# High and low halves of the attention output taken straight from the sums' bank, without a float32 copy

**Trace summary.** The page is one execution under the profiler, slowest core; times in us unless marked ns, Lnnn a source line. Parts: engine busy times, 40 slices in busy tenths (PEclk is TensorE's granted clock), DMA queues, the critical chain, the costliest instruction groups (busy, mean ns, idle before and its releaser), DMA issues.

```text
span 718.0 us, 12506 instructions
## 1 busy us (share of the span) xinstructions
PE 699.3 (97%) x3988; PEld 603.2 (84%) x3988; DVE 404.4 (56%) x734; ACT 316.0 (44%) x614; POOL 393.8 (55%) x451
## 2 busy tenths in 40 slices
PE   6799999999999899999999999999999999999997
PEld 4666666676666599999999999989999999999996
DVE  5788998989998434522454444434452245444443
ACT  5777887887776311111343333431111134334332
POOL 4676877778675823414665545463341465554541
PEclk9899999999999999999999999999999999999999
DMA  8235334433512211102131222323111212112202
GB/s 230 83 98 146 106 92 130 136 93 101 149 41 102 77 66 46 30 36 70 56 89 58 58 64 80 105 78 140 44 34 31 76 49 86 58 58 70 76 15 88
DMA packets 25115, 58.30 MB, mean 81 GB/s; under 512 B 3476, under 2 KB 5524, under 8 KB 25096
## 3 DMA queue, kind: packets, MB, share of 16 engines
q1 hardware_dynamic: 23368, 54.92, 25.8%
q10 hardware_dynamic: 1728, 3.15, 1.2%
HBM read 51.40 MB, written 3.15 MB: 76 GB/s over the span
## 4 chain that ended last, share of the span: by engine, by line
PE 86%; DVE 8%; issue 4%; DMA 1%; ACT 1%; SPq 0%; DVEq 0%; POOL 0%
PE bank L912 22%; PE bank L914 22%; PE bank L913 22%; PE bank L851 7%; PE bank L837 6%; PE bank L868 4%; PE bank L871 3%; DVE pt L657 2%; DVE minus_max L699 2%; DVE k_mask L647 2%; PE bank L824 1%; DVE x_low L692 1%; DMA both_raw<-k_t 0%; DMA q_mask<-k_mask 0%; DVE row_sum_eps L672 0%
## 5 line engine op out<-in xcount | busy, mean ns | idle before, releaser
L350 POOL TENSOR_TENSOR gate_cell<-identity 1x1 f32<-1x1 f32 x145 | 28.7, 198 | 296.2 <-PE bank L914 236.5
L425 POOL TENSOR_TENSOR ring_low<-ring_raw,ring_high 128x512 fp32r<-128x512 f32 (+2 forms) x52 | 106.9, 2055 | 4.3
L493 ACT ACTIVATE weights<-bank,minus_max 128x768 f32<-128x768 f32 x96 | 86.6, 902 | 40.5 <-DVE minus_max L699 35.1
L699 DVE TENSOR_REDUCE minus_max<-bank 128x1 f32<-128x768 f32 x96 | 91.7, 955 | 20.9 <-PE bank L871 19.8
L390 POOL TENSOR_SCALAR weights<-weights,row_inv,row_uniform 128x768 f32<-128x768 f32 x96 | 97.2, 1019 | 0.0
L912 PE MATMUL bank<-x_high,ring_high 128*128 x288 | 96.3, 334 | 0.0
L914 PE MATMUL bank<-x_high,ring_low 128*128 x288 | 96.2, 334 | 0.0
L913 PE MATMUL bank<-x_low,ring_high 128*128 x288 | 96.2, 334 | 0.0
L837 PE MATMUL bank<-identity,weights 128*128 128x128 f32 x576 | 84.3, 280 | 5.5 <-DVE pt L657 3.9
L914 PE MATMUL bank<-y_high,ring_low 128*128 128x384 f32 x256 | 86.2, 337 | 0.0
L913 PE MATMUL bank<-y_low,ring_high 128*128 128x384 f32 x256 | 86.2, 337 | 0.0
(11 more groups left out here) (94 smaller groups left out, 1330.2 us busy)
## 6 DMA issues: line engine op xcount, KB each, us to landing
ring_raw<-w_up SPq DMA_DIRECT2D x12, 768.0 KB, 4.3
ring_raw<-w_in SPq DMA_DIRECT2D x32, 256.0 KB, 2.7
out_raw<-w_out SPq DMA_DIRECT2D x32, 256.0 KB, 2.6
q_raw<-q_t SPq DMA_DIRECT2D x16, 384.0 KB, 4.7
k_raw<-k_t SPq DMA_DIRECT2D x16, 384.0 KB, 5.6
both_raw<-q_t SPq DMA_DIRECT2D x16, 192.0 KB, 3.2
both_raw<-k_t SPq DMA_DIRECT2D x16, 192.0 KB, 3.4
v_raw<-v_r SPq DMA_DIRECT2D x16, 192.0 KB, 2.4
```

What stands on the lines that cost most here:

```text
L425: nc.gpsimd.tensor_tensor(ring_low[n][:, 0:cols], ring_raw[n][:, 0:cols], ring_high[n][:, 0:cols].bitcast(F32), ALU.subtract).then_inc(rin ...
L493: nc.scalar.activation(weights[:, i, :].rearrange("p (j k) -> p j k", j=2), bank[:, 2 * (i % 2):2 * (i % 2) + 2, 0:HALF], ACT.Exp, bias=mi ...
L699: nc.vector.tensor_reduce(minus_max[:, s:s + 1], bank[:, 2 * (i % 2):2 * (i % 2) + 2, 0:HALF], AX.XY, ALU.max, negate=True).then_inc(max_r ...
```

**Old kernel.**

| | us |
|---|---|
| median of 3 runs | 719.15 |
| profiled execution, its own time | 719.83 |
| its span in the profile | 718.0 |
| TensorE matmul busy | 699.3 (97%) |
| VectorE busy | 404.4 (56%) |
| ScalarE busy | 316.0 (44%) |
| GpSimd busy | 393.8 (55%) |

**Task.**

```python
mask = q_bucket[:, :, :, None] == k_bucket[:, :, None, :]
scores = np.where(mask, scale * np.matmul(q, k.transpose(0, 1, 3, 2)), -1000000000.0)
attn = np.exp(scores - np.max(scores, axis=-1, keepdims=True))
attn = attn / (np.sum(attn, axis=-1, keepdims=True) + 1e-09)
x = np.matmul(attn, v).transpose(0, 2, 1, 3).reshape(B * S, H * D)
h = np.maximum(np.maximum(x @ w1, x @ w2), x @ w3)
x = h @ w_out
h = x @ w_in
g = np.where(h >= 1, h, np.where(h <= -1, 0.0, (h + 1) ** 2 / 4))
out = g @ moe2_w_out
```

**Modification.**

`x_sum` and its semaphore `x_low_ready` are gone. ScalarE rounds the bank's 64x384 sums directly into `x_high`, at the start of the slot that follows the head's last product, before its copy of the transposes; VectorE then subtracts `x_high` from the same bank into `x_low`, where its copy into `x_sum` stood. The bank is free after the subtraction.

```diff
# scalar engine
-        def evict(pair, s, j, begun):
+        def round_x(pair, s, j):
             if j == 0:
                 act.wait_ge(attended, 2 * pair + (head + 1))
-                if begun >= 2 or head + 2 * begun >= 2:
-                    act.wait_ge(x_low_ready, pair + (1 if head % 2 == 0 else 0))
-            nc.scalar.activation(x_sum[own, j * HALF:(j + 1) * HALF], bank[held_in, 6 + head % 2, 0:HALF],
-                                 ACT.Copy).then_inc(evicted, 1)
-
-        def round_x(pair):
-            act.wait_ge(evicted, 4 * pair - 4)
-            high_of(x_high[:, bass.ds(pair - 2, 1), :].rearrange("p a q -> p (a q)"),
-                    x_sum[:, :]).then_inc(x_high_ready, 1)
+            at_x = (own, bass.ds(pair + head // 2, 1), slice(j * HALF, (j + 1) * HALF))
+            high_of(x_high[at_x].rearrange("p a q -> p (a q)"),
+                    bank[held_in, 6 + head % 2, 0:HALF]).then_inc(x_high_ready, 1)
         def slots(pair, begun, last):
             for s in range(SLOTS):
                 n, i = s // TILES, s % TILES
+                if i == 0 and SLOTS * begun + s >= LAG_OUT:
+                    for j in two:
+                        round_x(pair, s, j)
                 bringing = begun or s >= LAG_T
                 if bringing:
                     bring_first(pair, s, 2 * begun)
...
-                if begun >= 2 and s == 2:
-                    round_x(pair)
...
         for s in range(LAG_T):
+            if s == 0:
+                for j in two:
+                    round_x(PAIRS, 0, j)
             bring_first(PAIRS, s, 4)
-            if s < 2:
-                evict(PAIRS, 0, s, 2)
-        round_out(PAIRS - 2)
         for head in (1, 2):
             for j in two:
-                evict(PAIRS, head * TILES, j, 2)
-        round_out(PAIRS - 1)
+                round_x(PAIRS, head * TILES, j)
# vector engine
-        def evict(pair, s, j, begun):
+        def evict(pair, s, j):
-            if j == 0:
-                dve.wait_ge(attended, 2 * pair + (head + 1))
-                if begun >= 2 or head + 2 * begun >= 2:
-                    dve.wait_ge(x_low_ready, pair + (1 if head % 2 == 0 else 0))
-            nc.vector.tensor_copy(x_sum[own, j * HALF:(j + 1) * HALF],
-                                  bank[held_in, 6 + head % 2, 0:HALF]).then_inc(evicted, 1)
-
-        def split_low(pair):
-            at_x = (slice(None), bass.ds(pair - 2, 1), slice(None))
-            dve.wait_ge(x_high_ready, pair - 1)
-            nc.vector.tensor_tensor(x_low[at_x].rearrange("p a q -> p (a q)"), x_sum[:, :],
+            dve.wait_ge(x_high_ready, 4 * pair + (2 * head + j + 1))
+            at_x = (own, bass.ds(pair + head // 2, 1), slice(j * HALF, (j + 1) * HALF))
+            nc.vector.tensor_tensor(x_low[at_x].rearrange("p a q -> p (a q)"), bank[held_in, 6 + head % 2, 0:HALF],
                                     x_high[at_x].rearrange("p a q -> p (a q)").bitcast(F32),
-                                    ALU.subtract).then_inc(x_low_ready, 1)
+                                    ALU.subtract).then_inc(evicted, 1)
...
-                if begun >= 2 and s == TILES - 1:
-                    split_low(pair)
...
             bring_second(PAIRS, s, 4)
+            if s == 1:
+                for j in two:
+                    evict(PAIRS, 0, j)
...
-        for pair in (PAIRS - 2, PAIRS - 1):
-            dve.wait_ge(x_high_ready, pair + 1)
-            nc.vector.tensor_tensor(x_low[:, pair, :], x_sum[:, :], x_high[:, pair, :].bitcast(F32),
-                                    ALU.subtract).then_inc(x_low_ready, 1)
+        for head in (1, 2):
+            for j in two:
+                evict(PAIRS, head * TILES, j)
```

More of the change, by code:

```diff
@@ L122, in program @@
         *[(f"k_mask{i}", [P, S], F32R) for i in range(2)],
-        ("x_sum", [P, S], F32),
         *[(f"q_raw{i}", [P, S], F32) for i in range(2)],
@@ L158, in program @@
     k_main, k_mask = ([a[f"{n}{i}"] for i in two] for n in ("k_main", "k_mask"))
-    x_sum = a["x_sum"]
     q_raw, k_raw, v_raw, both_raw = ([a[f"{n}{i}"] for i in two] for n in ("q_raw", "k_raw", "v_raw", "both_raw"))
@@ L215, in program @@
     x_high_ready = sem("x_high_ready")
-    x_low_ready = sem("x_low_ready")
     ring_loaded = [sem(f"ring_loaded{i}") for i in two]
@@ L340, in _ @@
                     load_ring(w_in, c + n, c + (UP_CHUNKS + MID_CHUNKS + n), n)
-                    sp.wait_ge(x_low_ready, PAIRS + 2)
+                    sp.wait_ge(evicted, 2 * HEADS)
                     load_last(c + n, n)
@@ L545, in _ @@
         slots(PAIRS - 1, 2, True)
-        def round_out(pair):
-            act.wait_ge(evicted, 4 * pair + 4)
-            high_of(x_high[:, pair, :], x_sum[:, :]).then_inc(x_high_ready, 1)
         for s in range(LAG_T):
+            if s == 0:
+                for j in two:
+                    round_x(PAIRS, 0, j)
             bring_first(PAIRS, s, 4)
-            if s < 2:
-                evict(PAIRS, 0, s, 2)
-        round_out(PAIRS - 2)
         for head in (1, 2):
             for j in two:
-                evict(PAIRS, head * TILES, j, 2)
-        round_out(PAIRS - 1)
+                round_x(PAIRS, head * TILES, j)
         with act.Fori(0, BATCH) as b:
@@ L625, in _ @@
         nc.vector.memset(credit[:, 9:10], 0.0).then_inc(y_low_ready, 4)
-        nc.vector.memset(credit[:, 8:9], 0.0).then_inc(x_low_ready, 2)
         nc.vector.memset(credit[:, 5:6], 0.0).then_inc(dve_zeros, 1)
@@ L711, in slots @@
                     for j in two:
-                        evict(pair, s, j, begun)
+                        evict(pair, s, j)
                 if s % GROUP == 1 and (begun or s > 1):
```

**Estimate beforehand.** The prediction took TensorE to bound the attention stage. 9.4 us lost in twelve heads less 2.7 us gained in six pairs made about 6.5 us more; a little off for overlapping waits gave 725.0 us, range 720.0 to 727.5.

**Effect.** Change in run time: +0.81%.

The kernel takes 725.67 us in the median (723.62 to 725.82, 5 runs) where the kernel before takes 719.07 us: a ratio of 1.0081, 95% interval 1.0064 to 1.0098. It is slower, by 6.6 us in the medians.

The account below looks back on a forecast made before the run.

Parts of the forecast that it names:

- TensorE is full, so only its stops count: Attention stage: TensorE is busy 27.65 of 28.10 us in a pair of heads, so only its stops for others matter.
- 0.8 us lost in each even head: First slot: 0.98 us of roundings precede ScalarE's copy, so TensorE starts the next transposes near 152.1 us, not 151.27.
- 0.75 us lost in each odd head: A pair's other head: ScalarE's copy starts at 165.2 us, not 164.25; the last three transposes go near 166.2, not 165.94.
- 0.45 us gained from the subtraction that goes: Without the 1.75 us x_low subtraction on VectorE, TensorE no longer stands 0.45 us amid the next slot's transposes.
- VectorE's four subtractions cost what its four copies did: On VectorE, four copies become four subtractions of the same shape, taken to cost the same.
- A gain in six pairs: The removed long VectorE subtraction gives back about 0.45 us in each of six pairs, 2.7 us.
- Twelve heads lose: Heads with queries still rounded in that slot: one in pair two, ten in pairs three to seven, one in the last.
- The sum: 12 x 0.78 is 9.4 us lost; less 2.7 gained, about 6.5 us more; a little off for overlapping waits: 725.0 us.
- Behind the attention nothing changes: After the attention stage no time changes, since the first up-projection reads only early pairs.
- The other side: ScalarE reaches the roundings earlier, they fit before the transposes, only the gain remains: 716.5 us; faster by over 0.3% had 0.14.

**Why the prediction was right.**

The change made the kernel 6.6 us slower (725.67 against 719.07 us), because in the first slot of a head ScalarE makes two roundings of 0.49 us before its copy of the transposes, and TensorE may not start the next transposes until that copy has emptied their bank. The waits of TensorE's products for that copy add up to 7.4 us in eleven heads of the stretch from 60 to 235 us; before they were one of 0.3 us, beside five, 2.2 us in all, for VectorE's copy. With only the order changed, the copy first and the roundings behind it, the kernel took 716.39 us with the same ScalarE work, so the order is worth 9.3 us. With two more copies of the same shape in front of it in each head it took 737.43 us: each head with such a wait was 0.75 us longer again, 9.0 us in twelve, and the last head and the emptying of the pipeline 2.6 us.

- *TensorE is full, so only its stops count*: right. Its busy time per pair hardly moved (27.63 us of 28.08 before, 27.73 of 29.06 after), and nothing lost in one slot was caught up in another.
- *0.8 us lost in each even head*, 0.98 us of roundings less the slack before: slightly low. It measured 0.91 us. Counted from the head's first product, the copy's start moved by 1.04 us (1.43 to 2.47), and TensorE's transposes by 0.94 us (2.17 to 3.11), so 0.1 us was slack.
- *0.75 us lost in each odd head, and 0.45 us gained from the subtraction that goes*: the loss was right (0.69 us), the gain was the term that was mis-sized. The 0.45 us was the gap printed in front of the transposes after that subtraction (VectorE's 128x768 x_low, 1.75 us), but the whole slot was 0.62 us longer than it is without the delay, as the run of the kernel before with that subtraction cut to 128 columns showed: 27.46 us a pair for 28.08. An odd head thus nets 0.07 us, not 0.3.
- *VectorE's four subtractions cost what its four copies did*: right, 0.555 us in the median for both.
- *A gain in six pairs*: it was five. In the last pair the long subtraction took 0.96 us before, not 1.75, and TensorE had no such wait behind it.
- *Twelve heads lose* (those in whose first slot queries are still rounded): right. The thirteenth, the odd head of the last pair, has no rounding of queries in front; ScalarE starts its roundings at 225.49 us, 0.54 us after the slot's first product, TensorE waits for nobody, and the head is as long as before. By the trace, the queries' rounding is what makes ScalarE late elsewhere.
- *The sum*: 9.4 us lost less 2.7 us gained is 6.7 us; it was put at about 6.5 us, and a little was taken off for overlapping waits, which gave 725.0 us. By the traces the loss is 0.73 us in the first of the twelve heads, 0.91 us in each of six even ones and 0.69 us in each of five odd ones, about 9.6 us in all, less 5 times 0.62 us: 6.5 us. No overlap took anything off. The gain was too small by pair (0.45 for 0.62 us) and had one pair too many, the loss was 0.2 us low; that these errors nearly cancelled was luck.
- *Behind the attention nothing changes*: right. From the last head's first product to the end it is 498.99 us before and 498.95 us after.
- *The other side* (the roundings fit in before the transposes are there, only the gain remains, 716.5 us) did not happen by itself; VectorE was less late, but ScalarE was late for its own reason. Only once the copy goes first does the kernel reach that time, 716.39 us, and in part by luck: the odd heads gain 5 times 0.62 us, but five even heads lose 0.17 us each.

**What to carry to other kernels.**

When work moves to an engine that is not full, ask what stands behind it in that engine's program order, not how busy the engine is: 1.1 us more in a pair with 6 us to spare on ScalarE cost TensorE 1.60 us of every pair, 0.98 us net of what the removed subtraction gave back. Put the instruction that frees a buffer for the bound engine first, and work whose result is needed late behind it. To size what a removed wait gives back, compare the length of the slot with and without it rather than take the gap that the trace prints.

**What the runs showed of the hardware.**

The long subtraction was slow for a reason that did not depend on its size. In the kernel before, both its inputs are in SBUF, and all six inside the pipeline ran beside GpSimd's three normalisings of 0.97 us each. Five started 1.01 us after the start of the first of these, when the second had just begun, and took 1.75 us; in the run with the subtraction cut to 128x128, the same five took 1.09 us. The sixth started 0.98 us after it, between the first and the second, and took 0.96 us, and 0.30 us when cut. Coming late cost 0.79 us either way. GpSimd's three, 2.90 us without such a neighbour, took 3.62 us beside a long one that came late and 3.67 us beside the one that did not, 2.96 and 3.01 us beside the short ones. So the two engines took turns instead of sharing. The views of the tile x_low, before and with the short subtraction, and the sixth one before:

```profile
L692 DVE TENSOR_TENSOR x_low<-x_sum,x_high x6: 958/1751/1756, 78.6 to 219.0; 128x768 f32 x5, 128x768 fp32r<-128x768 f32 x1
```

```profile
L692 DVE TENSOR_TENSOR x_low<-x_sum,x_high x6: 298/1088/1091, 79.9 to 217.3; 128x128 f32 x5, 128x128 fp32r<-128x128 f32 x1
```

```profile
218.03 3.67 POOL L390 TENSOR_SCALAR weights<-weights,row_inv,row_uniform 128x768 f32<-128x768 f32 x3
...
219.01 0.96 DVE L692 TENSOR_TENSOR x_low<-x_sum,x_high 128x768 fp32r<-128x768 f32 x1
```

After the change the subtraction has one input in the bank, and all 32 took 0.537 to 0.561 us: most of them beside a GpSimd instruction with two inputs in SBUF, two beside its normalisings (which took 2.90 us there) and some beside none. The Trainium skill, "SBUF — State Buffer", section "Who interferes with whom", says that a VectorE instruction with two SBUF inputs contends with a GpSimd instruction that reads SBUF, over a port pair under an exclusive lock, and that one with at most one SBUF input does not, outside the two-port modes, which it says a tensor_tensor does not have. These numbers agree on both points. The new form is better for VectorE, 24.21 us a pair for 25.71, and the delay of its copy that went with the long subtraction is what the kernel with the copy first turns into time.

Also unexpected: in the run with two more copies in front, ScalarE's copy into the spare tile, which signals no semaphore, let the next instruction start 0.37 and 0.39 us after its own start, while after a rounding of the same shape that signals one the next started 0.50 us after. The semaphore alone does not explain it: the rounding of the queries signals one too, and in the changed kernel the next instruction started 0.74 us after it in an odd head (it took 0.84 us) and 0.86 us after it in the even head before (0.83 us). What makes the difference was not tried.
